# Two FFN layers on one core: when the convolution's taps run, and which engine empties the last bank

## The diff under test

The taps of a group's first chunk (c % 4 == 0) were in offsets 0, 1, 6 and 7 of the second-layer stages before it, and go to a list of offsets. The second chunk of a group (c % 4 == 1) keeps its list of taps but for the sixth and seventh, which go from period offset 1 to 3; its high and low splits go from offsets 2 and 3 to offset 4. At the very end of the kernel ScalarE makes one of the two copies out of the last stage's bank x, with a semaphore of its own.

```diff
         if c % GROUP == 0:
-            return NPAIR * (stage_of(c, 0) - GROUP + i // 4) + (0, 1, 6, 7)[i % 4]
+            return NPAIR * (stage_of(c, 0) - GROUP) + [4, 5, 6, 7, 8, 12, 13, 14, 15, 16, 20, 21, 22, 24][i]
+        if c % GROUP == 1:
+            return NPAIR * (stage_of(c, 0) - 1) + [-2, -1, -1, 0, 0, 3, 3, 3, 4, 4, 4, 5, 5, 5][i]
         return NPAIR * (stage_of(c, 0) - 1) + [-2, -1, -1, 0, 0, 1, 1, 3, 4, 4, 4, 5, 5, 5][i]
...
     def hi_a_period(c):
-        return NPAIR * stage_of(c, 0) - (17 if c % GROUP == 0 else 6)
+        return NPAIR * stage_of(c, 0) - (17 if c % GROUP == 0 else 4 if c % GROUP == 1 else 6)
     def low_a_period(c):
-        return NPAIR * stage_of(c, 0) - (12 if c % GROUP == 0 else 5)
+        return NPAIR * stage_of(c, 0) - (12 if c % GROUP == 0 else 4 if c % GROUP == 1 else 5)
...
 ScalarE, after its loop:
-            from_y(NSTAGE - 1)
+            last = NSTAGE - 1
+            main_free(last)
+            eng.wait_ge(s_x, NPAIR * (last + 1))
+            eng.activation(main[LOW, :], bank_x(last)[HIGH, :], ACT.Copy).then_inc(s_endx, 1)
+            from_y(last)
...
 VectorE, from_x:
-                eng.tensor_copy(main[LOW, :], bank_x(s)[HIGH, :]).then_inc(s_fromx[1], 1)
+                if s < NSTAGE - 1:
+                    eng.tensor_copy(main[LOW, :], bank_x(s)[HIGH, :]).then_inc(s_fromx[1], 1)
...
 VectorE, sum_main:
-                eng.wait_ge(s_fromx[emptier(s)], from_x_before(s) + 2)
+                if s < NSTAGE - 1:
+                    eng.wait_ge(s_fromx[emptier(s)], from_x_before(s) + 2)
+                else:
+                    eng.wait_ge(s_endx, 1)
```

More of the change, by code:

```diff
@@ L218, in mixed_two_layer_ffn @@
         s_relu = sem("s_relu")
+        s_endx = sem("s_endx")
         s_fromy = sem("s_fromy")
```

## What the kernel has to compute

```python
w = softmax(weight, axis=-1)                      # (8 heads, 7 taps)
out = einsum('hk,bskhg->bshg', w, windows(x))     # x: (2, 4096, 192)
x = out.reshape(8192, 192)
h = x @ w_in_1;  g = h * sigmoid(h);              x = g @ w_out_1   # 192 -> 2048 -> 192
h = x @ w_in_2;  g = where(h > 0, h, exp(min(h, 0)) - 1)
return g @ w_out_2
```

## Baseline

| | before |
|---|---|
| time, median of 3 | 1031.45 us |
| time of the profiled execution | 1031.88 us |
| its span | 1030.1 us |
| PE busy | 1016.5 us (99%) |
| DVE busy | 804.1 us (78%) |
| ACT busy | 803.7 us (78%) |
| POOL busy | 188.2 us (18%) |
| granted TensorE clock, in tenths, all 40 slices | 9 |
| chain that ended last | PE 87%, DVE 7%, issue 3%, ACT 1% |

### Profiler output for the unedited kernel

How to read it: one execution, slowest core, us unless ns; L and a number is a source line. 1 busy time by engine, 2 the same in 40 slices (tenths; PEclk the granted TensorE clock), 3 DMA queues, 4 the chain that set the end, 5 groups by cost and what they waited for, 6 DMA issues and landing times.

```text
span 1030.1 us, 22427 instructions
## 1 busy us (share of the span) xinstructions
PE 1016.5 (99%) x9256; PEld 953.0 (93%) x9256; DVE 804.1 (78%) x962; ACT 803.7 (78%) x930; POOL 188.2 (18%) x139
## 2 busy tenths in 40 slices
PE   8999999999999999999999999999999999999998
PEld 7999999888999999888899999888889999988887
DVE  7979787777988867767897875787788887576766
ACT  7887878878867767878877777888796776788785
POOL 0100014333200001333310000243330000033330
PEclk9999999999999999999999999999999999999999
DMA  6321000001000000000100000000011000000000
GB/s 180 91 69 31 14 2 1 17 17 32 17 16 17 17 1 1 7 12 17 32 17 17 17 17 1 1 17 7 11 32 32 2 1 2 2 1 16 17 7 26
DMA packets 19957, 21.47 MB, mean 21 GB/s; under 512 B 4496, under 2 KB 14736, under 8 KB 19856
## 3 DMA queue, kind: packets, MB, share of 16 engines
q1 hardware_dynamic: 19552, 19.64, 7.1%
q10 hardware_dynamic: 304, 0.40, 0.1%
HBM read 13.74 MB, written 6.29 MB: 19 GB/s over the span
## 4 chain that ended last, share of the span: by engine, by line
PE 87%; DVE 7%; issue 3%; ACT 1%; SPq 1%; DMA 1%; DVEq 0%; ACTq 0%
PE ring L947 44%; PE hid L914 43%; DVE glo L710 2%; DVE mixa L610 1%; DVE tail L768 1%; DVE tail L760 1%; DVE main L761 0%; DVE stg L723 0%; DVE tail L771 0%; DMA stg<-w_in 0%; DVE g L723 0%; ACT g L553 0%; ACT g L551 0%; DVE wi L649 0%; DMA tap<-tap_rows 0%
## 5 line engine op out<-in xcount | busy, mean ns | idle before, releaser
L914 PE MATMUL hid<-xs,wi 64*128 64x512 f32 x4335 | 864.7, 377 | 2.7 <-DVE wi L642 0.9
L947 PE MATMUL ring<-ghi,wo 64*128 64x512 f32 x3054 | 763.3, 377 | 5.5 <-DVE tail L771 2.4
L914 PEld LDWEIGHTS hid<-xs,wi 64*128 64x128 f32 x4335 | 695.6, 186 | 33.1 <-DVE g L723 3.3
L947 PEld LDWEIGHTS ring<-ghi,wo 64*128 64x128 f32 x3054 | 486.3, 186 | 27.2 <-issue 8.5
L947 PE MATMUL ring<-glo,wo 64*128 64x512 f32 (+1 forms) x1092 | 396.6, 376 | 0.0
L710 DVE TENSOR_TENSOR glo<-g,ghi 128x1024 fp32r<-128x1024 f32 x214 | 261.3, 1221 | 66.6 <-ACT ghi L520 66.6
L394 POOL TENSOR_TENSOR gsum<-glo 128x512 fp32r<-128x512 f32 x124 | 179.4, 1447 | 695.5 <-DVE glo L710 695.5
L947 PEld LDWEIGHTS ring<-glo,wo 64*128 64x128 f32 (+1 forms) x1092 | 203.0, 186 | 5.9
L546 ACT ACTIVATE g<-hid 128x1024 f32<-128x1024 f32 x126 | 128.6, 1020 | 69.2 <-PE hid L914 67.0
L947 PE MATMUL ring<-gsum,wo 64*128 64x512 f32 x472 | 177.5, 376 | 0.0
L520 ACT ACTIVATE ghi<-g 128x1024 fp32r<-128x1024 f32 x127 | 133.5, 1051 | 47.8 <-PE ring L947 47.2
(11 more groups left out here) (78 smaller groups left out, 554.7 us busy)
## 6 DMA issues: line engine op xcount, KB each, us to landing
stg<-w_in SPq DMA_DIRECT2D x16, 256.0 KB, 3.2
outT<-main SPq DMA_DIRECT2D x16, 256.0 KB, 2.0
xa<-x_rows SPq DMA_DIRECT2D x15, 259.0 KB, 3.1
outT<-tail SPq DMA_DIRECT2D x16, 128.0 KB, 2.3
xb<-x_rows SPq DMA_DIRECT2D x30, 65.5 KB, 2.9
stg<-w_out SPq DMA_DIRECT2D x16, 96.0 KB, 2.3
stg<-w_out SPq DMA_DIRECT2D x16, 64.0 KB, 2.2
stg<-w_out SPq DMA_DIRECT2D x16, 32.0 KB, 2.1
```

What stands on the lines that cost most here:

```text
L914: return eng.matmul(hidden_part(u, t), wt, in_turn(mv), start=start, stop=stop)
L947: return eng.matmul(to, wo[layer(s)][rows, j, k:k + P], in_turn(tile[rows, v % NG, t * TOK:(t + 1) * TOK]), start=rows != LOW and j == 0 a ...
```

## On the chip

Faster: a run takes 0.73% less time than it did.

| | before | after |
|---|---|---|
| time | 1031.45 us (median of 4 runs, 1031.4 to 1032.1) | 1024.09 us (median of 4 runs, 1023.9 to 1024.4) |
| span of the profiled execution | 1030.1 us | 1022.4 us |
| PE busy | 1016.5 us | 1013.1 us |

The ratio is 0.9927, with a 95% interval of 0.9914 to 0.9939: 7.4 us faster. The forecast was 3.0 us. The granted clock is 1.0 in both runs.

What follows compares the result with a forecast made beforehand. TensorE, busy for 99% of the span, was taken to bound the kernel almost everywhere. Gains of 2.4 + 0.6 = 3.0 us off 1031.45 us gave 1028.4 us, range 1027.2 to 1030.2.

Steps and rivals of the forecast that it cites:

- Three waits of 0.8 us for the tail sum go: Where a second-layer stage gives way to the next group's first layer, TensorE's tail-sum waits vanish: 3 x 0.8 = 2.4 us.
- The ELU waits are led by bank copies that stay; I count nothing for them: At the ELU of line 723, three TensorE waits of 0.3 us at most were expected to stay: no gain counted.
- ScalarE's copy takes 0.6 us off the end: At the kernel's end, ScalarE copies main, so the tail sum starts at 1025.45 instead of 1026.05: 0.6 us off.
- The crowded period brings a new wait: After each of three bank changes, TensorE waits about 1.5 us longer, so 1033 us; slower was given 0.07.

## Looking back

### Why the prediction was right in kind and too small

**The main cause.** The kernel got 7.4 us faster, 1024.09 us instead of 1031.45 us, because VectorE no longer holds convolution taps in the period just ahead of a bank change; 3.9 us of that came at bank changes where the forecast counted nothing. With the first chunk's tap list alone the kernel took 1027.89 us against the 1031.87 us that the kernel before took in the same series, 4.0 us less. With the second chunk's move alone it took 1028.20 us, 3.7 us less. That the place counts, and not the spreading, is shown by two kernels that differ in it: with the first tap of a stage two periods ahead of the bank change 1026.47 us, with the same tap one period ahead 1030.70 us.

**"Three waits of 0.8 us for the tail sum go": right, a little undersized.** They went, and the stages there got 3.05 us shorter over the three groups, not 2.4. The 0.8 us is the idle time of an engine whose matmuls overlap in the records. In the steady rows each of these matmuls is drawn 0.376 us long while a new pair starts every 0.216 us, so the first 0.16 us of every stall is covered by the matmul before it. From start to start, the first of these waits took 0.95 us more than 0.216 us, and the pair behind it another 0.07 us: 1.02 us lost, and 3.1 us for three.

**"The ELU waits are led by bank copies that stay; I count nothing for them": this is the step that failed.** It put at nothing what came to 3.9 us, and it has two errors in it. The first is the cause. The bank copies stay, but they need not start as late as they did. At the bank change of the fifth stage (its timeline starts with a gate difference at 179.76 us) a tap of 0.74 us ran on VectorE from 180.89, and the copy out of the bank started at 181.67, as soon as the tap was through, without idle time. The chain of waits goes from this copy to TensorE, and I took the copy as bound by TensorE:

```profile
181.58 0.05 PE ring L947
181.63 0.03 issue
181.66 0.02 DVEq L765
181.68 0.68 DVE tail L760
```

But line 765, by which the chain goes, is the wait of the tail sum for bank y, which only happened to end at 181.63. The copy itself waits for bank x, in line 759, and the last product for bank x ended at 180.97, just after the tap had started. So the copy stood 0.7 us behind a bank that was ready. Behind it stand a second copy, the tail sum and the ELU (183.84), and TensorE waits for the ELU before it can use that half of `hid` again. With the tap one period earlier, the copy came 1.35 us after the gate difference instead of 1.91 us, 0.14 us after its bank was ready, and the stage took 0.56 us less.

The second is the size. The list of waits shows 1.5 us of ELU waits in all (0.8 on `stg`, 0.7 on `g`), less than half of what the stages gained there. Here is one such stall of the kernel before, in the timeline of TensorE:

```profile
184.46 0.38 PE L947 MATMUL ring<-gsum,wo 64*128 64x512 f32 x1
184.49 0.38 PE L947 MATMUL ring<-glo,wo 64*128 64x512 f32 x1
185.11 0.48 PE L914 MATMUL hid<-xs,wi 64*128 64x512 f32 x1 [0.25 <-DVE g L723]
185.12 0.48 PE L947 MATMUL ring<-ghi,wo 64*128 64x512 f32 x1
185.43 0.38 PE L914 MATMUL hid<-xs,wi 64*128 64x512 f32 x1
```

The bracket says 0.25 us. From start to start it is 0.62 us (184.49 to 185.11) where 0.22 would do, so 0.41 us are lost, and the next pair loses another 0.10 us (0.32 from 185.11 to 185.43). One bank change further on, at 216.5 us, the view of waits names nothing, and the starts are 0.41 us apart: 0.30 us are lost with the pair after it. Summed over all starts from 60 to 1015 us that are over 0.25 us behind the one before, less 0.216 us each, the stalls of the kernel before are 9.6 us and those after 3.1 us; the idle time in the same stretch is 4.6 us and 0.9 us. So the idle time showed half of the loss. Perfetto Trace Analysis in the Trainium skill, in the section "Tensor Engine Instruction (MATMUL, LD_WEIGHTS)", says that the profiler estimates the end of a matmul and does not observe it. The rows here agree in so far as every matmul of the steady stretches is drawn 0.376 us long, though a new pair starts every 0.216 us.

**"ScalarE's copy takes 0.6 us off the end": right, 0.1 us too large.** The last stage got 0.48 us shorter, and in the four kernels without this copy it got no shorter. The tail sum started 0.11 us behind ScalarE's read of bank y, where the forecast had both start together. Both engines read halves of one PSUM bank at once, and the copies kept their 0.59 and 0.68 us.

**"The crowded period brings a new wait": it did not, but another period did.** Three mixb taps, both splits and the gate parts in one period cost TensorE nothing. But the new list of the first chunk has a tap at offset 5 of stage 4 (the fifth stage of a group), and there it gave some back. VectorE and GpSimd after the change:

```profile
164.82 0.68 DVE L806 TENSOR_TENSOR xs<-tail,xd 64x512 fp32r<-64x512 f32 x1
165.43 1.84 DVE L617 SCALAR_TENSOR_TENSOR mixa<-xa,tap,mixa 128x512 f32<-128x512 f32 x1
167.20 1.20 DVE L730 SCALAR_TENSOR_TENSOR g<-g,hid 128x1024 f32<-128x1024 f32 x1
...
164.99 1.74 POOL L397 TENSOR_TENSOR gsum<-glo 128x512 fp32r<-128x512 f32 x1 [2.82 <-DVE glo L717]
```

The tap took 1.84 us instead of 0.74, and the next ELU came late: matmul starts lie 0.38 us too far apart in all at 168.5 us. In the next two groups the same stall is the 0.3 us that the list of waits after the change still has for the ELU on `g`. The kernel with a stage's first tap two periods ahead of the bank change has taps at offsets 4 and 6 of that stage and none at 5; there this stall is absent, and stage 4 gained 0.56 us instead of 0.16. That is 0.4 us a group, 1.2 us in all. It is most of why that kernel took 1026.47 us and the one with the first chunk's list alone 1027.89; of the rest, stage 6 took back 0.1 us a group, and the start, which neither list touches, was 0.6 us shorter in its profiled execution.

### What to carry to other kernels

When one engine is 99% busy, what is left to win is in stalls of tenths of a microsecond; measure them from start to start of its instructions and not by the idle time shown, since the drawn length of a pipelined matmul hides the first part of each. And when a copy that frees a buffer starts the instant that the instruction ahead of it on its engine ends, look up which wait is the copy's own and when that ended, before you believe the releaser that the chain names: here it was the wait of a later instruction, and the tap in front of the copy was late work that could be moved. A filler instruction is cheapest where the next thing on that engine has slack; here one period of difference decided 4.2 us.

### What the runs showed of the hardware

A tap on VectorE (two of its inputs lie in SBUF) that comes up while GpSimd runs its sum is held until GpSimd is through. After the change the tap at 165.43 ended at 167.27, 0.54 us after GpSimd's sum (164.99 + 1.74 = 166.73). In the kernel before, the second of two taps behind each other shows the same in these lines of both engines (the two taps take 0.75 and 1.65 us; the sum ends at 269.40 and the second tap at 269.94):

```profile
267.51 2.43 DVE L610 SCALAR_TENSOR_TENSOR mixa<-xa,tap,mixa 128x512 f32<-128x512 f32 x2
...
264.59 1.29 POOL L394 TENSOR_TENSOR gsum<-glo 128x512 fp32r<-128x512 f32 x1 [3.27 <-DVE glo L710]
267.68 1.72 POOL L394 TENSOR_TENSOR gsum<-glo 128x512 fp32r<-128x512 f32 x1 [1.80 <-DVE glo L710]
```

A tap of 128x512 that starts ahead of GpSimd's sum keeps its 0.74 us, and then it is the sum that gets longer: all 24 sums of the kernel before that start while such a tap runs take 1.72 to 1.74 us, and the one at 264.59, with no tap beside it, takes 1.29 us. All six such taps that start during a sum end 0.55 us after it. SBUF — State Buffer in the Trainium skill, in the section "SBUF: two separate sides", says that the port pair shared by VectorE and GpSimd is an exclusive lock: whichever starts first holds it for the whole instruction, against VectorE operations with two SBUF inputs too. The rows agree for whichever of the two engines comes second, as far as the start and end times of GpSimd's sums can be trusted. No run here took GpSimd's sum away to test it by itself.
